# An attention rebuilt in split one-pass parts, with each row maximum ahead of the low parts in VectorE's program

## The chip, the cores and the metric

One NeuronCore of a Trainium2 chip runs one program. The metric is the device time of one execution in microseconds. Three executions of the kernel before took 1103.39, 1103.47 and 1104.02 us.

## What is computed

Three stages follow each other, all in fp32. The change touches the first.

1. Masked attention over 2 batches of 8 heads, 768 positions, 64 columns a head. `proj` has 6 columns; the signs of `q @ proj` and `k @ proj` make a bucket number for each position, and a query sees only the keys of its own bucket.
2. A feed-forward layer, `x @ w_in` (512 to 2048), gated by a sigmoid, then `@ w_out`.
3. A mixture of 8 experts: noisy logits, the two best experts of each of 1536 tokens, each expert 512 to 1024 to 512.

```python
mask = q_bucket[:, :, :, None] == k_bucket[:, :, None, :]
scores = scale * np.matmul(q, k.transpose(0, 1, 3, 2))
scores = np.where(mask, scores, -1000000000.0)
scores = scores - np.max(scores, axis=-1, keepdims=True)
attn = np.exp(scores)
attn = attn / (np.sum(attn, axis=-1, keepdims=True) + 1e-09)
return np.matmul(attn, v).astype(np.float32)
```

## The kernel before, in words

The five engines have a program each, written out by hand; an engine runs its own in order, and semaphores tie the programs together. A head has six blocks of 128 queries; here a block is called a unit, and there are 96. For precision a factor is split into a high part (rounded to the one-pass matmul type fp32r) and a low part (what is left).

**Preparation of a head** (`prepare`, L1025 to L1059, nine steps laid between the units of the head before it). SP loads q, k and v with positions on partitions (`load_qk`, `load_v`); POOL splits q and k (`split_qk`, L447); TensorE turns the parts by matmuls with an identity (L1020) and multiplies them with `proj` (L1045); VectorE makes mask bits of the signs (`mask_bits`, L755); TensorE turns the bits (L1057); ScalarE copies each bank from PSUM into QA, QB, KA, KB (`part`, L583). QB and KB hold a part of q or k and the mask bits below it, so that a score outside the bucket falls by 2^100.

**A unit u.** `scores` (L1061) is four matmuls of 384 columns into the PSUM pair SP[u % 2]; it waits for the exponential of u - 2. VectorE's `row_max` (L718) takes the maximum of 768 columns (L726) and four small steps make scale and bias of it. ScalarE's exponential (L594) writes ES and sums the rows. VectorE divides by the sum (`quotient`, L744). TensorE turns the unit with six transposes into PT (`turn`, L1073), ScalarE copies PT to PTS (`turned`, L586). For three units together `values` (L1081) multiplies the 64 columns of V with 384 columns of PTS for six key chunks, in fp32 (L1090; two instructions each); ScalarE and VectorE split the output O into XH and XL (L600, L751).

**Order on TensorE** (`head`, L1095): for each unit j the transposes of unit u - 2, the scores of unit u + 1, a preparation step, a third of a V product, and a second preparation step. Each engine unrolls the first two and the last two heads and loops over the pairs between them. In every head POOL also splits a slice of the first feed-forward weights.

**Behind the attention** two up products of the feed-forward stage (`up`, L1135) are laid between the last V products; then `block1` runs. Its first down product (L1155) needs the chain XH, sigmoid (L634), gate (L806), high part (L639), low part (L811). Of the second half of these weights SP starts the loads when the last V product is done; POOL splits them from then on.

Of the kernel before, what the change touches and what calls it, by code (L numbers as in the profile page):

```python
# [4 lines left out]
F32 = mybir.dt.float32  # L5
# [23 lines left out]
def build(nc, q, k, v, proj, w_in, w_out, w_gate, w_noise, noise, w1, w2, out, yr, ys):  # L29
    P = 128  # L30
    B, H, S, D = q.shape
    HEADS = B * H
    NB = proj.shape[1]
    QT = S // P
    GT = 3
    GQ = GT * P
    NG = QT // GT
    DM = H * D
# [20 lines left out]
    KM = D + 2 * NB  # L59
    PREP = 9  # L60
# [3 lines left out]
    BITS = P.bit_length() - 1  # L64

    ctx = ExitStack()
    with ctx:
# [24 lines left out]
        TQ = [sb(f"TQ{n}", [P, QT, 2 * D], F32R, room) for n in range(2)]  # L92
        TK = [sb(f"TK{n}", [P, QT, 2 * D], F32R, room) for n in range(2)]
        V = [sb(f"V{n}", [P, QT, D], F32, room) for n in range(2)]
        MT = [sb(f"MT{n}", [P, 2, QT, 2 * NB], BF16, room) for n in range(2)]
        QA = [sb(f"QA{n}", [P, S], F32R, room) for n in range(2)]
        QB = [sb(f"QB{n}", [P, S], F32R, room) for n in range(2)]
        KA = [sb(f"KA{n}", [P, S], F32R, room) for n in range(2)]
        KB = [sb(f"KB{n}", [P, S], F32R, room) for n in range(2)]
        PTS = [sb(f"PTS{n}", [P, QT, GQ], F32, room) for n in range(2)]  # L100
# [8 lines left out]
        room = ExitStack()  # L109
        XL = sb("XL", [P, DC, N], F32R, room)  # L110
# [14 lines left out]
        ES = sb("ES", [P, 2, 2, GQ], F32, room)  # L125
        QK = sb("QK", [P, 2, QT, D], F32, room)
        PJ = sb("PJ", [P, NB], F32, room)
        PJS = sb("PJS", [P, 2 * NB], F32R, room)
        BT = sb("BT", [P, 2 * QT, NB], F32, room)
        MX = sb("MX", [P, 2], F32, room)  # L130
        SC = sb("SC", [P, 2], F32, room)
        NBI = sb("NBI", [P, 2], F32, room)
        RS = sb("RS", [P, 2], F32, room)
        RIV = sb("RIV", [P, 2], F32, room)
# [36 lines left out]
        sb("room3", [P, 13 * DM], F32)  # L171
        NIL = sb("NIL", [P, 1], F32)
        ident = sb("ident", [P, P], F32)
        ident_b = sb("ident_b", [P, P], BF16)
        ident_r = sb("ident_r", [P, P], F32R)
# [22 lines left out]
        PT = pb("PT", [P, 2, BANK], room)  # L198
# [20 lines left out]
        idents_ready = sem("idents_ready")  # L219
        consts_ready = sem("consts_ready")  # L220
        proj_loaded = sem("proj_loaded")
        small_loaded = sem("small_loaded")
        qk_loaded = sem("qk_loaded")
        v_loaded = [sem(f"v_loaded{n}") for n in range(2)]
        q_high = sem("q_high")
        k_high = sem("k_high")
        tq_ready = sem("tq_ready")
        tk_ready = sem("tk_ready")
        prep_ready = sem("prep_ready")
        prep_act = sem("prep_act")  # L230
        prep_dve = sem("prep_dve")
        bits_step = sem("bits_step")
        low_bits = sem("low_bits")
        proj_high = sem("proj_high")
        s_ready = sem("s_ready")
        max_ready = sem("max_ready")
        scale_ready = sem("scale_ready")
        bias_ready = sem("bias_ready")
# [3 lines left out]
        p_ready = sem("p_ready")  # L242
        t_ready = sem("t_ready")
        pt_ready = sem("pt_ready")
        o_ready = sem("o_ready")
        x_high = sem("x_high")
        x_ready = sem("x_ready")
# [49 lines left out]
        gathered = [[sem(f"gathered{c}_{t}") for t in range(NT)] for c in range(TOPK)]  # L297
# [6 lines left out]
        q_v = q.rearrange("b h (p j) d -> (b h) p (j d)", p=P)  # L304
        k_v = k.rearrange("b h (p j) d -> (b h) p (j d)", p=P)
        v_v = v.rearrange("b h (p j) d -> (b h) p (j d)", p=P)
        out_v = out.rearrange("(b p j) d -> b p j d", b=B, p=P)
# [3 lines left out]
        def over_heads(engine, body, split=False):  # L311


            pairs = HEADS // 2
            for h in range(2):
                body(h, h, 0)
            bounds = [(1, pairs // 2), (pairs // 2, pairs - 1)] if split else [(1, pairs - 1)]
            for lo, hi in bounds:
                with engine.Fori(lo, hi) as pair:
                    for par in range(2):  # L320
                        body(pair * 2 + par, par, pair, lo // (pairs // 2))
            for h in range(HEADS - 2, HEADS):
                body(h, h % 2, pairs - 1)

        def inside(h, ahead):

            return not (isinstance(h, int) and h + ahead >= HEADS)

        def x_cols(xt, pair, s):

            batch, chunk = (pair // DC, pair % DC)
            return xt[:, :, :].rearrange("p c n -> p (c n)")[:, bass.ds(chunk * N + batch * S + s * GQ, GQ)]

        def pt_place(s, jq):

            return PTS[s][:, :, jq * P:(jq + 1) * P].rearrange("p (b c) n -> p b c n", b=2)


# [3 lines left out]

        def prep_bank(h, n):

            return O if isinstance(h, int) and h == 0 and n % 2 else PR
# [10 lines left out]
        def _(sp):  # L356
            def load_qk(h):

                at_least(sp, tq_ready, h)
                at_least(sp, tk_ready, h)  # L360
                sp.dma_start(QK[:, 0, :, :].rearrange("p j d -> p (j d)"), q_v[h]).then_inc(qk_loaded, 16)
                sp.dma_start(QK[:, 1, :, :].rearrange("p j d -> p (j d)"), k_v[h]).then_inc(qk_loaded, 16)

            def load_v(h, par):

                at_least(sp, o_ready, (h - 1) * NG)
                sp.dma_start(V[par][:, :, :].rearrange("p j d -> p (j d)"), v_v[h]).then_inc(v_loaded[par], 16)

# [11 lines left out]
            def head(h, par, pair, batch=None):  # L380
                if inside(h, 2):
                    load_qk(h + 2)
                if inside(h, 1):
                    load_v(h + 1, 1 - par)

            load_qk(0)
            load_v(0, 0)
            sp.dma_start(PJ[0:D, :], proj).then_inc(proj_loaded, 16)
            sp.dma_start(PJ[D:2 * D, :], proj).then_inc(proj_loaded, 16)
            load_qk(1)  # L390
            for n in range(CPE):
                load_chunk(0, n, w_in[:, 0:F], w_out, 0, 0)
            sp.dma_start(WG[:, :, 0:E], w_gate.rearrange("(c p) e -> p c e", p=P)).then_inc(small_loaded, 16)
            sp.dma_start(WG[:, :, E:2 * E], w_noise.rearrange("(c p) e -> p c e", p=P)).then_inc(small_loaded, 16)
            sp.dma_start(NZ[:, :, :].rearrange("p (b j) e -> p b (j e)", b=B),
                         noise.rearrange("(b p j) e -> p b (j e)", b=B, p=P)).then_inc(small_loaded, 16)
            over_heads(sp, head)


            sp.wait_ge(o_ready, HEADS * NG)  # L400
            for n in range(CPE):
                load_chunk(1, n, w_in[:, F:2 * F], w_out, 0, F)
            sp.wait_ge(zero_ready, 1)
# [19 lines left out]
            for t in range(NT):  # L423
                sp.wait_ge(gathered[1][t], 16)
                sp.dma_start(out_v[t // QT, :, t % QT, :], GA[:, t, :]).then_inc(out_stored, 16)
# [6 lines left out]
        def _(pool):  # L432
            pool.memset(ident[:, :], 0.0).then_inc(zeroed, 1)
            pool.memset(NIL[:, :], 0.0).then_inc(nil_ready, 1)
# [12 lines left out]
            def split_qk(h, par):  # L447

                wait_apart(pool, nil_ready, (qk_loaded, (h + 1) * 32), (prep_ready, (h - 1) * PREP))
                q_hi, k_hi = TQ[par][:, :, 0:D], TK[par][:, :, D:2 * D]  # L450
                high(q_hi, QK[:, 0, :, :], [QT, D], q_high)
                high(k_hi, QK[:, 1, :, :], [QT, D], k_high)
                pool.wait_ge(q_high, h + 1)
                pool.tensor_tensor(TQ[par][:, :, D:2 * D], QK[:, 0, :, :], q_hi.bitcast(F32), ALU.subtract)\
                    .then_inc(tq_ready, 1)
                pool.wait_ge(k_high, h + 1)
                pool.tensor_tensor(TK[par][:, :, 0:D], QK[:, 1, :, :], k_hi.bitcast(F32), ALU.subtract)\
                    .then_inc(tk_ready, 1)
# [15 lines left out]
            def head(h, par, pair, which=None):  # L474
                if which is None:
                    which = pair // SPP
                off = (pair - which * SPP) * SLICE
                if isinstance(h, int) and h == 0:
                    for n in range(CPE):
                        pool.wait_ge(raw_loaded[0][n], 16)  # L480

                if par == 0:
                    split_high(0, which, off, SLICE)
                else:
                    split_low(0, which, off, SLICE, pair)
                if inside(h, 2):
                    split_qk(h + 2, par)
# [867 lines left out]
```

## Time and profile before

| | us |
|---|---|
| median of three executions | 1103.47 |
| the profiled execution | 1102.11 |
| its span in the trace | 1099.9 |
| TensorE busy | 1039.6 (95%) |
| VectorE busy | 438.6 (40%) |
| ScalarE busy | 396.7 (36%) |
| POOL busy | 448.7 (41%) |

The span runs from the first to the last instruction; the time of an execution has some 2 us around it. PE is TensorE's matmuls, PEld its weight loads, DVE VectorE, ACT ScalarE, POOL GpSimd, SP SyncE. A matmul's duration reaches to the modelled end of its pipeline, so of matmuls that follow each other the distance of the starts is the cost of one. The granted clock is a share of 2.4 GHz. The slowest of these engines in a stage is not found from the whole span: the attention is the first third, the feed-forward stage the next quarter, the experts the rest.

### The profile page before, as it was taken

What the parts mean: (1) busy time and instruction counts of PE and PEld (TensorE: products, weight loads), DVE (VectorE), ACT (ScalarE), POOL (GpSimd) and SP (SyncE); (2) the same over time, 40 slices, a digit from 0 to 9 for tenths busy, and PEclk for the clock granted to TensorE, in tenths of its full rate; (3) what the DMA queues carried; (4) which work ended last, traced back from release to release, by engine and by line L of the source; (5) the groups of instructions that cost most, each with busy time, mean ns of one, the idle gap of its engine ahead of it and who ended that gap; (6) DMA issues with size and microseconds to landing.
All of it is one profiled execution on the core that took longest, in us unless ns stands there. A gap on an engine that the chain in (4) does not pass through costs nothing.

```text
span 1099.9 us, 16125 instructions
## 1 busy us (share of the span) xinstructions
PE 1039.6 (95%) x5377; PEld 809.4 (74%) x5377; DVE 438.6 (40%) x1029; ACT 396.7 (36%) x684; POOL 448.7 (41%) x225
## 2 busy tenths in 40 slices
PE   6999999999999999999999994699999999999993
PEld 5766667667666578888787884588888888888883
DVE  2676777677775522222232226422222222222211
ACT  3666666676766522221121122121222122211220
POOL 3422232223230065000000190798884948986415
PEclk9999999999999999999999997799999999999997
DMA  6000100010000083010001305229042241351419
GB/s 213 15 23 22 43 21 21 22 43 22 21 21 12 5 325 124 1 39 1 1 1 39 129 25 192 58 70 332 25 178 99 93 173 63 139 182 39 144 28 239
DMA packets 41377, 89.14 MB, mean 81 GB/s; under 512 B 4528, under 2 KB 10672, under 8 KB 41328
## 3 DMA queue, kind: packets, MB, share of 16 engines
q1 hardware_dynamic: 30112, 62.74, 16.2%
q0 software_dynamic: 5168, 14.42, 5.1%
q10 hardware_dynamic: 6048, 11.27, 2.7%
q8 instruction: 37, 0.61, 0.2%
q14 instruction: 12, 0.10, 0.0%
HBM read 65.88 MB, written 22.54 MB: 80 GB/s over the span
## 4 chain that ended last, share of the span: by engine, by line
PE 87%; issue 4%; DVE 3%; POOL 2%; ACT 2%; DMA 1%; POOLq 0%; SPq 0%; DVEq 0%; ACTq 0%
PE O L1090 12%; PE PT L1078 7%; PE H L1284 5%; PE H L1286 5%; PE H L1285 5%; PE Y L1305 4%; PE Y L1307 4%; PE Y L1306 4%; PE HP L1135 4%; PE HP L1137 4%; PE HP L1136 4%; PE PR L1020 4%; PE SP L1067 3%; PE YP L1155 3%; PE SP L1069 3%
## 5 line engine op out<-in xcount | busy, mean ns | idle before, releaser
L445 POOL TENSOR_TENSOR W<-RAW,NIL 128x2048 fp32r<-128x2048 f32 (+2 forms) x44 | 144.8, 3290 | 324.4 <-DMA RAW<-in_moe_w_dram 244.1
L468 POOL TENSOR_TENSOR W<-RAW,W 128x2048 fp32r<-128x2048 f32 (+2 forms) x44 | 184.8, 4200 | 2.9
L1090 PE MATMUL O<-PTS,V 128*64 128x384 f32 x384 | 143.8, 498 | 0.0
L726 DVE TENSOR_REDUCE MX<-SP 128x1 f32<-128x768 f32 x96 | 91.7, 955 | 39.1 <-PE SP L1069 37.5
L445 POOL TENSOR_TENSOR TQ<-QK,NIL 128x384 fp32r<-128x384 f32 x16 | 14.2, 885 | 218.7 <-DMA QK<-in_k_dram 209.5
L1284 PE MATMUL H<-W,TXH 128*128 x248 | 99.8, 403 | 1.8 <-DVE TXL L984 1.8
L588 ACT ACTIVATE PTS<-PT 128x768 f32<-128x768 f32 x96 | 77.8, 810 | 65.8 <-PE PT L1078 65.5
L1305 PE MATMUL Y<-W,THH 128*128 x248 | 99.4, 401 | 2.0 <-DVE THL L990 2.0
L806 DVE TENSOR_TENSOR HP<-HP,SG 128x512 f32<-128x512 f32 x48 | 33.5, 699 | 168.8 <-ACT SG L634 168.8
L694 ACT ACTIVATE THH<-TH 128x512 fp32r<-128x512 f32 x62 | 33.7, 596 | 178.3 <-DVE YSB L996 171.1
L1286 PE MATMUL H<-W,TXL 128*128 x248 | 97.2, 392 | 0.0
L1285 PE MATMUL H<-W,TXH 128*128 x248 | 97.2, 392 | 0.0
L1307 PE MATMUL Y<-W,THL 128*128 x248 | 96.9, 391 | 0.0
L1306 PE MATMUL Y<-W,THH 128*128 x248 | 96.4, 389 | 0.0
L594 ACT ACTIVATE ES<-SP,NBI,SC 128x768 f32<-128x768 f32 x96 | 94.3, 983 | 0.0
L634 ACT ACTIVATE SG<-HP 128x512 f32<-128x512 f32 x48 | 28.7, 598 | 177.4 <-PE HP L1137 177.4
L746 DVE TENSOR_SCALAR ES<-ES,RIV 128x768 f32<-128x768 f32 x96 | 86.2, 898 | 0.3
L1078 PE MATMUL PT<-ident,ES 128*128 128x128 f32 x576 | 85.2, 285 | 0.0
L1078 PEld LDWEIGHTS PT<-ident,ES 128*128 128x128 f32 x576 | 62.8, 143 | 25.3 <-issue 21.7
L1090 PEld LDWEIGHTS O<-PTS,V 128*64 128x64 f32 x384 | 44.9, 136 | 47.9 <-issue 42.5
L984 DVE TENSOR_TENSOR TXL<-TX,TXH 128x512 fp32r<-128x512 f32 x31 | 21.4, 691 | 140.5 <-ACT TXH L684 140.5
L1067 PE MATMUL SP<-KA,QA 128*128 128x384 f32 x192 | 76.0, 396 | 0.6 <-ACT KB L583 0.6
(196 smaller groups left out, 1965.5 us busy)
## 6 DMA issues: line engine op xcount, KB each, us to landing
RAW<-in_moe_w_dram SPq DMA_DIRECT2D x32, 1024.0 KB, 9.7
result_slots<-ZERO SPq DMA_DIRECT2D x1, 7936.0 KB, 32.1
result_slots<-YSB ACTq DMA_DIRECT2D x31, 256.0 KB, 2.1
RAW<-in_moe_w_in_dram SPq DMA_DIRECT2D x4, 1024.0 KB, 8.9
RAW<-in_moe_w_out_dram SPq DMA_DIRECT2D x4, 1024.0 KB, 13.4
QK<-in_q_dram SPq DMA_DIRECT2D x16, 192.0 KB, 2.5
QK<-in_k_dram SPq DMA_DIRECT2D x16, 192.0 KB, 2.7
V<-in_v_dram SPq DMA_DIRECT2D x16, 192.0 KB, 2.3
```

What stands on the lines that cost most here:

```text
L445: pool.tensor_tensor(out, src, nil.to_broadcast(shape), ALU.add).then_inc(done, 1)
L468: pool.tensor_tensor(W[:, bass.ds(part + WPART + off, size)], RAW[slot * 2 + which][:, bass.ds(off, size)], W[:, bass.ds(part + off, size) ...
L594: act.activation(ES[:, ub, :, :], SP[ub][:, :, 0:GQ], ACT.Exp, bias=NBI[:, ub:ub + 1], scale=SC[:, ub:ub + 1], accum_out=RS[:, ub:ub + 1]) ...
L1067: pe.matmul(SP[ub][:, s, 0:GQ], QA[par][:, j * P:(j + 1) * P], KA[par][:, cols], start=True, stop=False)
L1078: last = pe.transpose(PT[:, c // GT, (c % GT) * P:(c % GT + 1) * P], ES[:, ub, c // GT, (c % GT) * P:(c % GT + 1) * P], ident[:, :])
L1090: last = pe.matmul(O[par * D:par * D + D, 0:GQ], V[par][:, c, :], PTS[s][:, c, :], start=(c == 0), stop=(c == QT - 1))
L1284: pe.matmul(hp, TXH[:, d, :], wh, start=(d == 0), stop=False)
L1285: pe.matmul(hp, TXH[:, d, :], wl, start=False, stop=False)
L1286: last = pe.matmul(hp, TXL[:, d, :], wh, start=False, stop=(d == DC - 1))
L1305: pe.matmul(Y2[:, :], THH[:, c, :], wh, start=(c == 0), stop=False)
L1306: pe.matmul(Y2[:, :], THH[:, c, :], wl, start=False, stop=False)
L1307: last = pe.matmul(Y2[:, :], THL[:, c, :], wh, start=False, stop=(c == FC - 1))
```

## The change

The host lays q and k out with the columns of two heads (a pair) on 128 partitions and positions along them, and v with positions on partitions, so nothing is turned for the scores. POOL scales q and splits q, k and v for whole pairs; the first pair is split on VectorE. Per pair TensorE multiplies the parts with `proj` (`bits`, twelve matmuls of 384 columns), VectorE makes bits, TensorE spreads them over 64 bucket rows (`one_hot`, four matmuls of 384 columns), ScalarE and VectorE make the masks OHQ and OHK of them, and SP copies the parts and the masks to their partitions in QA, KA, QB and KB: sixteen DMAs of 64 rows of 3 KB a pair.

A unit keeps its four score matmuls, now with 128 rows each. The maximum comes out negated and is the exponential's bias at once. The quotient goes. The six transposes of a unit fill banks of four, three banks for two units, in turn PT[0] and PT[1]; ScalarE copies each bank to PHI (`p_high`), VectorE subtracts that from the bank and writes PLO (`p_low`), which frees the bank. For two units `values` multiplies V's high and low parts, side by side as 128 weight columns, with 256 columns of PHI and of PLO, in one pass each; the two halves of O are added by ScalarE (`o_other`) and VectorE (`o_add`) into XT. The row sums' reciprocals are spread by TensorE (`spread`, twelve small fp32 products a pair), VectorE multiplies XT with them (`x_scaled`), ScalarE makes XH and POOL XL.

In VectorE's program of a period tau the maximum of unit tau + 2 stands ahead of the low parts of unit tau - 1. Tokens stand in natural order from here on. The second gathers at the end wait once for all first ones. Nothing else of the feed-forward and expert stages changes. The core of the diff:

```diff
@@ sync
+            def place(dst, to, src, at, done):
+                sp.dma_start(dst[to, :].bitcast(F32), src[at, :].bitcast(F32)).then_inc(done, 16)
+
+            def parts_a(p):
+                sp.wait_ge(q_low, p + 1)
+                sp.wait_ge(k_low, p + 1)
+                at_least(sp, s_ready, 2 * QT * p - QT)
+                place(QA[0], A, QHI, A, asm_a)
...
+            def masks_a(p):
+                sp.wait_ge(ohq_ready, 2 * (p + 1))
+                place(QB[0], C, OHQ, C, asm_a)
+                sp.wait_ge(ohk_ready, 2 * (p + 1))
+                place(KB[0], C, OHK, C, asm_a)
+
+            def all_b(p):
+                at_least(sp, s_ready, 2 * QT * p)
+                place(QA[1], C, QHI, C, asm_b)
...
+            for p in range(PAIRS):
+                parts_a(p)
+                if p:
+                    load_v(p)
+                if p + 1 < PAIRS:
+                    load_q(p + 1)
+                masks_a(p)
+                all_b(p)
+                if p + 1 < PAIRS:
+                    load_k(p + 1)
...
@@ scalar
+            for tau in range(-1, UNITS + 6):
+                if tau >= 4 and tau % 2 == 0 and (tau - 4) // 2 < STEPS_A:
+                    o_other((tau - 4) // 2)
+                if tau > 0 and tau // 12 + 1 < PAIRS and tau % 12 in (6, 7):
+                    one_hot_q((tau // 12 + 1) * 2 + tau % 12 - 6, PR)
+                if tau + 1 < UNITS:
+                    exps(tau + 1)
+                if 0 <= tau < UNITS:
+                    for n in groups(tau):
+                        p_high(n)
+                if tau >= 16 and tau % 12 in (4, 5):
+                    out_high((tau - 16) // 12, tau % 12 - 4)
@@ vector
-            def quotient(u, ub):
-                dve.wait_ge(rinv_ready, u + 1)
-                dve.tensor_scalar(ES[:, ub, :, :], ES[:, ub, :, :], RIV[:, ub:ub + 1], None, ALU.mult)\
-                   .then_inc(p_ready, 1)
+            def row_max(u):
+                dve.wait_ge(s_ready, u + 1)
+                dve.reduce_max(NMX[:, u:u + 1], SP[u % 2][:, :, 0:HALF], mybir.AxisListType.XY, negate=True)\
+                   .then_inc(max_ready, 1)
+
+            def p_low(n):
+                dve.wait_ge(ph_ready, n + 1)
+                dve.tensor_tensor(group(PLO, n), PT[n % 2][:, :], group(PHI, n).bitcast(F32), ALU.subtract)\
+                   .then_inc(pl_ready, 1)
...
+            for tau in range(-2, UNITS + 5):
+                p1 = tau // 12 + 1
+                if tau > 0 and p1 < PAIRS and tau % 12 == 5:
+                    bits(2 * p1, PR)
+                if tau >= 15 and tau % 12 in (3, 4):
+                    x_scaled((tau - 15) // 12, tau % 12 - 3)
+                if tau + 2 < UNITS:
+                    row_max(tau + 2)
+                if 0 < tau <= UNITS:
+                    for n in groups(tau - 1):
+                        p_low(n)
+                if tau >= 4 and tau % 2 == 0 and (tau - 4) // 2 < STEPS_A:
+                    o_add((tau - 4) // 2)
...
@@ tensor
-            def turn(u, ub):
-                pe.wait_ge(p_ready, u + 1)
-                at_least(pe, pt_ready, u)
...
+            def turn(u):
+                g = u // 2
+                parts = ((3 * g + 1, 0, 2, 2, None), (3 * g + 2, 2, 6, 0, 3 * g + 1)) if u % 2 else \
+                        ((3 * g, 0, 4, 0, 3 * g - 1), (3 * g + 1, 4, 6, 0, 3 * g))
+                pe.wait_ge(e_ready, u + 1)
+                for n, lo, hi, at, free in parts:
+                    if free:
+                        at_least(pe, pl_ready, free)
+                    for c in range(lo, hi):
+                        col = (at + c - lo) * P
+                        last = pe.transpose(PT[n % 2][:, col:col + P], ES[u % 2][:, c * P:(c + 1) * P], ident[:, :])
+                    last.then_inc(t_ready, 1)
+
+            def values(g, lo, hi):
+                h = g // NG
+                if lo == 0:
+                    at_least(pe, o_sum, g)
+                    pe.wait_ge(v_low, h + 1)
+                    pe.wait_ge(pl_ready, 3 * g + 2)
+                for c in range(lo, hi):
+                    if c == 2:
+                        pe.wait_ge(pl_ready, 3 * g + 3)
+                    for parts in (PHI, PLO):
+                        last = pe.matmul(O[:, 0:SQ].rearrange("p (t n) -> p t n", t=2), VS[h % 2][:, c, :],
+                                         parts[g % 2][:, :, c, :], start=(c == 0 and parts is PHI),
+                                         stop=(c == QT - 1 and parts is PLO))
+                if hi == QT:
+                    last.then_inc(av_done, 1)
...
+            def period(tau):
+                p1 = tau // 12 + 1
+                ahead = tau > 0 and p1 < PAIRS
+                if tau + 2 < UNITS:
+                    scores(tau + 2)
+                if 0 <= tau < UNITS:
+                    turn(tau)
+                if ahead and tau % 12 == 5:
+                    pr_turn(bits_ready, 2 * p1 + 2)
+                    bits(p1, 1, PR)
+                if ahead and tau % 12 in (6, 7):
+                    n = tau % 12 - 6
+                    pr_turn(ohk_ready, 2 * p1 + n + 1)
+                    one_hot(p1, n, 1, PR)
+                g = (tau - 2) // 2
+                if tau >= 2 and g < STEPS_A:
+                    if tau % 2:
+                        values(g, 3, QT)
                     else:
+                        values(g, 0, 3)
...
+                if tau >= 14 and tau % 12 in (2, 3):
+                    spread((tau - 14) // 12, tau % 12 - 2)
```

## Rows read from the trace of the kernel before

**Rows 1.** The page, part 4: the chain that ended last, by engine.

```profile
PE 87%; issue 4%; DVE 3%; POOL 2%; ACT 2%; DMA 1%; POOLq 0%; SPq 0%; DVEq 0%; ACTq 0%
```

**Rows 2.** Windows: busy us and instructions of each engine, granted clock, DMA share, GB/s.

```profile
200.00:250.00 50.00, 50.00 (x290) 33.89 (x289) 35.70 (x96) 34.56 (x63) 13.39 (x13) 1.00 0.11 35
```

**Rows 3.** The chain in order of time: start us, us, what.

```profile
211.18 1.24 PE PR L1045 x12
...
212.42 1.43 PE O L1090 x4
...
233.59 1.24 PE PR L1045 x12
```

**Rows 4.** Timeline of TensorE, two units: start us, us, instruction.

```profile
213.78 0.87 PE L1078 MATMUL PT<-ident,ES 128*128 128x128 f32 x6
...
214.41 0.42 PE L1067 MATMUL SP<-KA,QA 128*128 128x384 f32 x1
...
215.03 0.34 PE L1069 MATMUL SP<-KB,QB 76*128 76x384 f32 x1
...
215.21 0.34 PE L1020 MATMUL PR<-ident_r,TQ 128*64 128x128 f32 x3
...
226.23 0.45 PE L1020 MATMUL PR<-ident_r,TQ 128*128 128x128 f32 x3
...
226.61 1.50 PE L1090 MATMUL O<-PTS,V 128*64 128x384 f32 x4
```

**Rows 5.** Timeline of VectorE in the same unit.

```profile
215.41 0.96 DVE L726 TENSOR_REDUCE MX<-SP 128x1 f32<-128x768 f32 x1
```

**Rows 6.** Timeline of the feed-forward stage: TensorE goes on after VectorE.

```profile
663.50 0.69 DVE L811 TENSOR_TENSOR GL<-HP,GH 128x512 fp32r<-128x512 f32 x1 [0.66 <-ACT GH L639]
...
664.25 0.50 PE L1155 MATMUL YP<-W,GH 128*128 128x512 f32 x1
...
664.59 0.39 PE L1156 MATMUL YP<-W,GH 128*128 128x512 f32 x1
...
664.82 0.40 PE L1157 MATMUL YP<-W,GL 128*128 128x512 f32 x1
```

**Rows 7.** Groups by line and shape: xcount | busy us, mean ns | idle before.

```profile
L594 ACT ACTIVATE ES<-SP,NBI,SC 128x768 f32<-128x768 f32 x96 | 94.3, 983 | 0.0
...
L684 ACT ACTIVATE TXH<-TX 128x512 fp32r<-128x512 f32 x31 | 18.4, 593 | 17.8 <-PE TX L1268 17.8
...
L751 DVE TENSOR_TENSOR XL<-O,XH 64x384 f32 x24 | 13.3, 555 | 15.8 <-ACT XH L600 15.0 <-issue 0.8
```

**Rows 8.** The chain in order of time: four fp32 logit products.

```profile
488.94 1.07 PE LP L1175 x8
```

**Rows 9.** Timeline of the first head.

```profile
18.93 0.69 PE L1067 MATMUL SP<-KA,QA 128*128 128x384 f32 x1 [0.58 <-ACT KB L583]
...
20.61 0.96 DVE L726 TENSOR_REDUCE MX<-SP 128x1 f32<-128x768 f32 x1 [6.16 <-PE SP L1069]
...
32.46 1.14 PEld L1078 LDWEIGHTS PT<-ident,ES 128*128 128x128 f32 x6
```

**Rows 10.** Timeline of the end of the attention.

```profile
387.72 0.49 ACT L600 ACTIVATE XH<-O 64x384 fp32r<-64x384 f32 x1 [6.03 <-PE O L1090]
...
392.35 0.47 PE L1155 MATMUL YP<-W,GH 128*128 128x512 f32 x1 [1.74 <-DVE GL L811]
```

**Rows 11.** Timeline of TensorE ahead of the routing, and near the end.

```profile
668.86 3.68 PE L1228 MATMUL LP<-WG,YTE 128*128 128x16 f32 x32
...
1079.23 0.49 PE L1305 MATMUL Y<-W,THH 128*128 x1 [2.02 <-DVE THL L990]
```

**Rows 12.** Windows of 1 us: busy us of each engine, granted clock, DMA share, GB/s.

```profile
672.00:673.00 1.00, 0.54 (x5) 0.43 (x4) 0.34 (x2) 0.00 (x0) 0.00 (x0) 0.66 0.94 326
```

**Rows 13.** The page, part 6: weight loads, KB each, us to landing.

```profile
RAW<-in_moe_w_dram SPq DMA_DIRECT2D x32, 1024.0 KB, 9.7
```

**Rows 14.** Groups by line and shape: a low part on POOL.

```profile
L454 POOL TENSOR_TENSOR TQ<-QK,TQ 128x384 fp32r<-128x384 f32 x16 | 16.5, 1032 | 0.0
```

More of the change, by code:

```diff
@@ L58, in build @@
     FAR = 2.0 ** 100
[L59 to L60 removed]
+    ROWS = 4 * NB
     BANK = 512
@@ L301, in build @@
         block = ctx.enter_context(nc.Block())
[L304 to L307, printed above, removed]
+        out_v = out.rearrange("(t p) d -> t p d", p=P)
         yr_t = yr.rearrange("(t p) d -> p t d", p=P)
         ys_t = ys.rearrange("(t p) d -> t p d", p=P)
[L311 to L336, printed above, removed]
+        def x_cols(xt, g):
+            h, s = divmod(g, NG)
+            batch, chunk = divmod(h // 2, DC)
+            return xt[own(h), chunk, batch * S + s * SQ:batch * S + (s + 1) * SQ]
@@ L393, in _ @@
[L393 to L401, printed above, removed]
+            load_q(0)
@@ new lines, in _ @@
+            act.wait_ge(pop_ready, 2)
+            for m in range(2):
+                one_hot_q(m, PT[m])
+            for tau in range(-1, UNITS + 6):
[10 more added lines that the diff above has]
+                    out_high((tau - 16) // 12, tau % 12 - 4)
@@ L1115, in _, with pr_turn, bits @@
-            pe.wait_ge(ident_ready, 1)
-            pe.wait_ge(idents_ready, 3)
-            for n in range(PREP):
-                prepare(0, 0, n)
-            scores(0, 0, 0, 0, 0)
-            over_heads(pe, head)
+            last_use = [None]
+            def pr_turn(sem, value):
+                if last_use[0]:
+                    pe.wait_ge(*last_use[0])
+                last_use[0] = (sem, value)
+            def bits(p, n, bank):
+                pe.wait_ge(q_low, p + 1)
+                pe.wait_ge(k_low, p + 1)
+                cols = half_cols(n)
+                to = bank[0:ROWS, 0:HALF]
+                for i, (parts, at) in enumerate(((QHI, 0), (QHI, 2), (QLO, 0), (KHI, 1), (KHI, 3), (KLO, 1))):
+                    last = pe.matmul(to, PS[:, at, :], parts[:, cols], start=(i == 0), stop=(i == 5))
+                last.then_inc(bits_psum, 1)
@@ new lines, in spread @@
+            def spread(p, i):
+                pe.wait_ge(rinv_ready, 2 * p + 2)
+                pr_turn(x_ready, 2 * p + i + 1)
+                for n, j in enumerate((range(4), range(4, 6))[i]):
+                    for h in (2 * p, 2 * p + 1):
+                        u = h * QT + j
+                        last = pe.matmul(PR[own(h), n * P:(n + 1) * P], RIV[:, u:u + 1].to_broadcast([P, D]), ident[:, :],
+                                         start=True, stop=True)
+                last.then_inc(r_psum, 1)
@@ L1123, in w_at @@
+            for tau in range(-2, UNITS):
+                period(tau)
             def w_at(half, which, low, off, size):
```

682 lines of the change are left out of this document (366 added, 316 removed).

## The prediction

> **What bounds the kernel now.** I read the chain of waits first. It lies on TensorE for 87% of the span [rows 1]. The windows say the same of the attention: from 200 to 250 us TensorE is busy for all 50 us, VectorE for 35.70 and ScalarE for 34.56 [rows 2]. Along the chain, the twelve projection products of one head begin at 211.18 us and those of the next at 233.59 [rows 3]: a head takes 22.41 us, a row block of 128 queries (a "unit", six in a head) 3.735 us. TensorE's program is therefore the clock of the attention, and 96 units take 359 us. The largest item in it is the product with V: 1.43 us for two of a group's six key chunks [rows 3], that is 24 x 0.717 = 17.2 us for two heads, nearly 40% of them. Scores start at 18.93 us [rows 9], and the first down product of the next stage at 392.35 us [rows 10].
>
> **The pieces at TensorE's high clock.** In the timeline of a unit the six transposes start at 213.78, the four score matmuls at 214.41, and what follows them at 215.21 [rows 4]. So a transpose costs 0.105 us, the scores 0.80, and a matmul with 384 columns 0.18. The new V product takes its moving operand in one pass, as the scores do, with 256 columns and 128 weight columns. No row has that shape. Three matmuls with 128 columns take 226.61 - 226.23 = 0.38, so 0.127 each [rows 4], and one with 512 columns 0.23 [rows 6]. The price lies between 0.127 and 0.18; from 0.18 at 384 and 0.23 at 512 it goes down by 0.05 for each 128 columns, so I take **0.13**. Six of them stand in a period: 0.78 us, against 1.43 for a unit before. Were that all, the change would win.
>
> **The loop that the change closes.** In TensorE's new program a period tau issues scores(tau+2), then turn(tau), then half a V product. turn(tau) needs a PSUM bank which only VectorE's low part of the previous unit frees, and VectorE's program has row_max(tau+2) ahead of that low part. So the bank waits for a maximum, and the maximum waits for scores which TensorE has issued only just before. Nothing of TensorE's stands between scores and turn to fill that time, and behind the stalled transposes are queued the V products, the mask products and the next scores. Each period then is a round trip, counted from its first score:
>
> The last score starts at 0.62 and the maximum 0.38 later (215.03 to 215.41) [rows 4, 5]: 1.00. The maximum takes 0.96 [rows 5]: 1.96. The low part of 128x512 takes 0.69 [rows 6]: 2.65. TensorE goes on 0.06 after such an end (663.50 + 0.69 = 664.19, then 664.25), and the second matmul comes 0.34 after the first where the next one comes 0.23 after [rows 6], so a restart costs 0.06 + 0.11 = 0.17: 2.82. Four transposes: 3.24.
>
> In an odd period the V product follows: 4.02. In an even one the last two transposes need a second low part, 2.65 + 0.69 = 3.34, and the V product needs the sum of the two halves of O behind it on VectorE: 64x384 takes 0.555 and 128x512 0.69, so 64x256 some 0.42, up to 3.76; with 0.17 and 0.78 that is 4.71 [rows 6, 7]. The transposes end at 3.72 and lie within this. Two periods make **8.73 us, 4.37 a unit**, where a whole unit with its preparation takes 3.735 now.
>
> ScalarE stays inside: per two units two exponentials (0.98 each), three copies (0.59 each) and a small one, some 4.3 of 8.73 us [rows 7]; each high part is copied in the period before its low part. The removed quotient and the small VectorE steps gain nothing, since VectorE was not the bound.
>
> **Preparation, per two heads.** The old transposes, bits and mask transposes go. New on TensorE are twelve bit products and four mask products with 384 columns, 16 x 0.18 = 2.9 us; twelve fp32 products that spread the reciprocals, taken as two instructions each, at 0.125 apiece (0.105 by the transposes, 0.134 by the logits' eight in 1.07 us [rows 8]), 3.0 us; and some 0.5 us in which the shared PSUM bank goes back and forth. That is **6.4 us**, and it adds to the round trips, because it too stands behind the stalled transposes. Bounds: 5 and 8.
>
> What SP and POOL do lies beside this. Sixteen copies between partitions, 192 KB each, replace ScalarE's copies. For one head they are issued when the scores that read the old copy are done, and the next pair's bits want the K split behind them some seven periods, 30 us, later. At 9.7 us for 1 MB [rows 13] eight copies take 14 us; the K load after them, 384 KB, some 4 at the same rate; and POOL's two passes of 768 columns 4 us, by 1.03 for 384 [rows 13, 14]: 22 of 30 us. Should that cover fail, every microsecond late is paid eight times.
>
> **The sum.** Loads, splits and masks up to the first score: the proj load and VectorE's five passes end near 10.6 us, twelve bit products at the low clock add 4, masks and their copy 6; an estimate, of which I take 20.5 (18.9 to 25). The first period starts when its first exponential is done, 3.8 us later: 24.3. The 48 double periods take 419; the first and the last lack a part (-6); at the low clock the first five are longer (+7); seven preparations 45: 489.3. Behind them stand two up products of twelve matmuls (5.4), the last V product (1.6) and the last spread (3.0). Then the last scaling (0.8) and the chain from XH to the first down product, 387.72 to 392.35 = 4.63 [rows 10], which an up product covered in part and now nothing covers: 504.7. That is 112 us later than 392.35. The feed-forward and expert stages keep their instructions; tokens lie in natural order now, which changes addresses only. The profiled execution took 1102.11 us over a span of 1099.9, 0.1% under the median of 1103.47; 1102.1 + 112 = 1214, on the median **1215 us**.
>
> **Rivals.**
> *The clock falls.* At the start the score matmuls follow each other at the low level, 1.2 GHz (the maximum starts 1.68 us after the first score, not 1.00), and six weight loads of a turn take 1.14 us [rows 9]. The view of the granted clock shows 1.00 there and misses this. Later the granted clock fell within the microsecond from 672 (a mean of 0.66 in it), after 3.68 us in which TensorE had only 16-column matmuls; a wait of 2.02 us at 1077 to 1079 did not lower it [rows 11, 12]. In the new loop TensorE waits 1.7 to 1.9 us in each period, shorter than the longest wait that was survived, but every 4 us. At the low level a period is 1.68 + 0.96 + 0.69 + 0.2, four transposes at 0.19, six V matmuls at 0.24: 5.7 odd, 6.1 even; preparation 10.7. That is 23 us more for two heads: 1400 us if all of the attention ran so, about 1307 if half did. Against it speaks that V products and scores run without a gap, and that preparation makes longer dense stretches. The Trainium skill (TensorE: Matmul & The Clock Gate, A second HAM failure mode: psum-queue depth-cycling) tells of a kernel whose short waits between groups of matmuls made the clock swing between its levels. By that rule half of the stage would be low and the time 1307; no row here shows such a swing, and by the survived wait it would be 1215.
>
> *VectorE stays off the loop, and it is faster.* Place: the wait of turn() for the low part. If the maximum and the low part (1.65 us) were over before TensorE came to the transposes, the bound would be TensorE's own work: 0.80 + 0.63 + 0.78 + 6.4/12 = 2.74 us a unit, 263 us for 96 in place of 458, so 1215 - 195 = 1020 us. It decides from the point at which TensorE has some 2 us of other work between a unit's scores and the transposes; the program has none there, so it gets 3 in 100.
>
> *The copies between partitions land late.* If they ran at half the rate of the weight loads, 22 us would become 36 and a pair would stand 6 us: 1263.
>
> **How the numbers follow.** The round trip at the high clock has 0.52, a clock that falls for a part of the stage 0.36, late copies or a longer preparation 0.09, VectorE off the loop 0.03. The first case by itself spans 1185 (preparation 5, a quicker restart, 4.2 a unit) to 1250 (V matmuls at 0.18 add 30 us). Its own end below and two thirds of the stage at the low clock above make the range, 1183 to 1335. A difference under 0.2% can't be told from none here. Only the second rival is faster (0.03); no change would need two errors that cancel (0.01).
>
> **What would show it.** The profile after should show row maxima that begin 0.4 us after the last score and low parts right behind them; transposes whose wait ends with VectorE's low part, 1.7 us in each period; TensorE busy well under all of the time; and two units in 8.5 to 9 us away from the preparation. The prediction is wrong if TensorE's waits in the attention end with ScalarE or a DMA, if matmuls of 384 columns follow at 0.32 late in it, or if two units take under 7 us.

## The result, and the profile after

Over four runs the changed kernel takes 1221.85 us (1209.29 to 1225.33), beside 1103.43 us (1102.41 to 1104.02) for the kernel before on the same chip: 1.1054 of its time, 95% interval 1.0971 to 1.1137. It is slower by 118 us. The profiled execution is the shortest of the four, 1209.29 us with a span of 1207.5.

The chain that ended last has a different make-up: TensorE's 87% [rows 1] are 78, and VectorE's 3% are 13.

```profile
PE 78%; DVE 13%; issue 4%; ACT 2%; POOL 1%; DMA 1%; SPq 0%; POOLq 0%; DVEq 0%; ACTq 0%
```

The windows over the attention (busy us and instructions of TensorE, weight loads, VectorE, ScalarE, POOL; granted clock; DMA share; GB/s) answer to [rows 2]:

```profile
50.00:100.00 50.00, 34.39 (x181) 27.22 (x179) 23.74 (x38) 20.85 (x42) 15.20 (x11) 0.80 0.21 50
100.00:200.00 100.00, 66.21 (x411) 51.87 (x412) 52.81 (x82) 47.12 (x94) 27.89 (x22) 0.95 0.38 97
200.00:300.00 100.00, 70.46 (x379) 55.50 (x378) 46.33 (x75) 40.94 (x83) 25.73 (x20) 0.81 0.30 76
300.00:400.00 100.00, 64.97 (x428) 51.22 (x429) 54.42 (x82) 47.37 (x95) 33.76 (x25) 0.98 0.34 81
400.00:475.00 75.00, 50.74 (x283) 41.16 (x280) 35.64 (x58) 33.84 (x68) 10.58 (x9) 0.84 0.21 55
```

No engine is full any more. TensorE, which was busy for all of the window of [rows 2], is busy for about two thirds; VectorE and ScalarE for about half. That is what engines that wait for each other in turn would show. The clock column shows a second thing: it was 1.00 [rows 2] and is now between 0.80 and 0.98.

The waits from 100 to 450 us (engine, line, what it waited for: us, times, longest) say who waits for whom:

```profile
ACT PHI L704 <- PE PT L1189: 171.5, 105, 3.5
PE PT L1189 <- DVE PLO L847: 115.2, 73, 1.7
...
DVE NMX L842 <- PE SP L1175: 103.9, 69, 3.8
```

TensorE's transposes wait for VectorE's low part, and VectorE's maximum, which stands ahead of that low part, waits for TensorE's scores: a ring. ScalarE's high part waits for TensorE's transposes, but the low part that needs it comes a period later, so ScalarE follows the ring and does not hold it up. The timeline (start us, us, instruction) shows one turn of the ring, an even period and the odd one behind it:

```profile
301.00 0.34 PE L1174 MATMUL SP<-KA,QA 128*128 128x384 f32 x1
...
301.54 0.34 PE L1175 MATMUL SP<-KB,QB 128*128 128x384 f32 x1
...
301.91 0.96 DVE L842 TENSOR_REDUCE NMX<-SP 128x1 f32<-128x768 f32 x1 [1.00 <-PE SP L1175]
302.79 1.28 DVE L847 TENSOR_TENSOR PLO<-PT,PHI 128x512 fp32r<-128x512 f32 x2
303.62 0.95 PE L1189 MATMUL PT<-ident,ES 128*128 128x128 f32 x6 [1.74 <-DVE PLO L847]
303.98 0.41 DVE L854 TENSOR_TENSOR XT<-O,TBF 64x256 f32<-64x256 f32 x1
304.44 0.39 PE L1203 MATMUL O<-PHI,VS 128*128 128x256 f32 x1
...
305.26 0.34 PE L1174 MATMUL SP<-KA,QA 128*128 128x384 f32 x1
...
306.17 0.96 DVE L842 TENSOR_REDUCE NMX<-SP 128x1 f32<-128x768 f32 x1 [1.78 <-PE SP L1175]
307.05 0.68 DVE L847 TENSOR_TENSOR PLO<-PT,PHI 128x512 fp32r<-128x512 f32 x1
...
307.78 0.66 PE L1189 MATMUL PT<-ident,ES 128*128 128x128 f32 x4 [1.43 <-DVE PLO L847]
...
308.99 0.34 PE L1174 MATMUL SP<-KA,QA 128*128 128x384 f32 x1
```

The even period lasts from 301.00 to 305.26, 4.26 us, the odd one 3.73: 7.99 us for two units; the same distance elsewhere at the high clock is up to 8.24.

The pairs of heads show the clock. The larger part of each pair's spread of the reciprocals is one entry in TensorE's timeline, of sixteen instructions (a second entry holds the other eight):

```profile
208.43 1.98 PE L1216 MATMUL PR<-ident,RIV 128*64 128x128 f32 x16
...
272.96 1.98 PE L1216 MATMUL PR<-ident,RIV 128*64 128x128 f32 x16
...
329.83 1.09 PE L1216 MATMUL PR<-ident,RIV 128*64 128x128 f32 x16
...
385.24 1.09 PE L1216 MATMUL PR<-ident,RIV 128*64 128x128 f32 x16
```

The same sixteen instructions take 1.98 us in some pairs and 1.09 in others, and the pairs take 64.5, 56.9 and 55.4 us. The end of the attention, which answers to [rows 10], is here:

```profile
495.85 0.76 PE L1299 MATMUL YP<-W,GH 128*128 128x512 f32 x1 [5.05 <-DVE GL L935]
```

The first down product starts at 495.85 in place of 392.35, 103.5 us later. The rest takes 1207.5 - 495.85 = 711.7 us, where it took 707.6: from this first product to 501 us the starts lie 0.43 us apart, not 0.23, which for twelve products makes 2.4 of the 4 us.

### The profile page after: what moved, and what is told of

The parts are those of the page before. It is cut to its first block, busy times and chain, and to the rows that moved or that the text cites. A ratio compares the mean times of both kernels' runs of the same rounds, so it can differ in the third digit from the quotient of the medians.

```text
span 1207.5 us, 14833 instructions
## 1 busy us (share of the span) xinstructions
PE 994.1 (82%) x5123; PEld 811.5 (67%) x5123; DVE 424.6 (35%) x706; ACT 359.4 (30%) x653; POOL 488.0 (40%) x248
## 4 chain that ended last, share of the span: by engine, by line
PE 78%; DVE 13%; issue 4%; ACT 2%; POOL 1%; DMA 1%; SPq 0%; POOLq 0%; DVEq 0%; ACTq 0%
PE O L1203 7%; PE PT L1189 7%; DVE PLO L847 5%; PE H L1428 5%; PE H L1429 5%; PE H L1430 5%; PE Y L1451 4%; PE Y L1449 4%; PE Y L1450 4%; DVE NMX L842 4%; PE SP L1174 4%; PE HP L1279 4%; PE HP L1281 4%; PE HP L1280 4%; PE SP L1175 3%
## 5 line engine op out<-in xcount | busy, mean ns | idle before, releaser
L532 POOL TENSOR_TENSOR W<-RAW,NIL 128x2048 fp32r<-128x2048 f32 (+1 forms) x44 | 144.9, 3293 | 251.4 <-DMA RAW<-in_w_dram 251.3
L573 POOL TENSOR_TENSOR W<-RAW,W 128x2048 fp32r<-128x2048 f32 (+1 forms) x44 | 184.5, 4194 | 3.5
L704 ACT ACTIVATE PHI<-PT 128x512 fp32r<-128x512 f32 x144 | 86.0, 597 | 223.2 <-PE PT L1189 223.2
L842 DVE TENSOR_REDUCE NMX<-SP 128x1 f32<-128x768 f32 x96 | 91.9, 958 | 154.6 <-PE SP L1175 154.4
L847 DVE TENSOR_TENSOR PLO<-PT,PHI 128x512 fp32r<-128x512 f32 x144 | 94.2, 682 | 2.5 <-ACT PHI L704 2.3
L1203 PE MATMUL O<-PHI,VS 128*128 128x256 f32 x288 | 91.8, 342 | 0.4
L696 ACT ACTIVATE ES<-SP,NMX 128x768 f32<-128x768 f32 x96 | 86.1, 897 | 9.8 <-DVE NMX L842 8.8
L1203 PE MATMUL O<-PLO,VS 128*128 128x256 f32 x288 | 83.2, 312 | 0.0
L1299 PE MATMUL YP<-W,GH 128*128 128x512 f32 x192 | 76.0, 396 | 5.1 <-DVE GL L935 5.1
L1279 PE MATMUL HP<-XH,W 128*128 128x512 f32 x192 | 76.4, 398 | 0.0
```

What stands on the lines that cost most here:

```text
L532: pool.tensor_tensor(out, src, nil.to_broadcast(shape), ALU.add).then_inc(done, 1)
L573: pool.tensor_tensor(W[:, bass.ds(part + WPART + off, size)], RAW[slot * 2 + which][:, bass.ds(off, size)], W[:, bass.ds(part + off, size) ...
L842: dve.reduce_max(NMX[:, u:u + 1], SP[u % 2][:, :, 0:HALF], mybir.AxisListType.XY, negate=True)\
L847: dve.tensor_tensor(group(PLO, n), PT[n % 2][:, :], group(PHI, n).bitcast(F32), ALU.subtract)\
L1203: last = pe.matmul(O[:, 0:SQ].rearrange("p (t n) -> p t n", t=2), VS[h % 2][:, c, :], parts[g % 2][:, :, c, :], start=(c == 0 and parts is ...
```

## The experiments

The theory: TensorE and VectorE run one ring (scores, maximum, low part, transposes, V product), which closes because the maximum stands ahead of the low parts; the clock is a smaller loss on top. The rivals: the clock alone; TensorE's own work; late copies. Each run was timed beside the kernel before on its own chip (medians 1101.6 to 1103.4 us). Three dots stand for lines that are not shown, and the declarations of new tensors are not shown either.

### The low parts first

```diff
+                if 0 < tau <= UNITS:
+                    for n in groups(tau - 1):
+                        p_low(n)
                 if tau + 2 < UNITS:
                     row_max(tau + 2)
-                if 0 < tau <= UNITS:
-                    for n in groups(tau - 1):
-                        p_low(n)
```

> VectorE's program of a period has the low parts first and the maximum of two units later behind them; nothing else differs. Theory (round trip through VectorE): the transposes no longer wait for a maximum, since the high part that a low part needs was copied in the period before. What is left in a period is TensorE's own work: scores 0.80, six transposes 0.63, six V matmuls at 0.117 = 0.70, and a twelfth of some 7 us of preparation = 0.58, together 2.7 us a unit where the changed kernel takes 4.0 and its preparation. 96 units take about 260 us and the whole about 1010 to 1050 us, faster than the kernel before; VectorE, busy 2.4 us a unit, then has little room. The wait of the transposes for a low part falls from 115 us in the attention to under 30. Rival (the clock alone, or another wait, makes the change slow and the order does not matter): 1180 to 1225 us, as the changed kernel or with its low-clock stretches taken out.

Measured: 1050.84 us, 0.9535 of the kernel before (0.9519 to 0.9551). Two statements of VectorE's program, exchanged, are worth 171 us and turn the change from a loss into a gain. The 171 us hold the clock's share too, since the granted clock is 1.00 in this version from 50 to 300 us. The time came out just above the expected span of 1010 to 1050, and the waits from 50 to 300 us say why:

```profile
PE O L1203 <- DVE XT L854: 30.4, 40, 0.9
...
PE PT L1189 <- DVE PLO L847: 5.4, 18, 0.3
```

The wait of the transposes has all but gone. A new one stands behind it, of the V product for the sum of the two halves of O, which comes behind the maximum in VectorE's period:

```profile
149.95 1.28 DVE L847 TENSOR_TENSOR PLO<-PT,PHI 128x512 fp32r<-128x512 f32 x2
...
151.15 0.95 DVE L842 TENSOR_REDUCE NMX<-SP 128x1 f32<-128x768 f32 x1
...
152.01 0.40 DVE L854 TENSOR_TENSOR XT<-O,TBF 64x256 f32<-64x256 f32 x1
...
152.47 0.39 PE L1203 MATMUL O<-PHI,VS 128*128 128x256 f32 x1 [0.74 <-DVE XT L854]
```

### The maximum twice

```diff
                 dve.wait_ge(s_ready, u + 1)
+                dve.reduce_max(SCR[:, u:u + 1], SP[u % 2][:, :, 0:HALF], mybir.AxisListType.XY, negate=True)
                 dve.reduce_max(NMX[:, u:u + 1], SP[u % 2][:, :, 0:HALF], mybir.AxisListType.XY, negate=True)\
```

> VectorE takes each unit's maximum twice, first into a scratch column that nothing reads. Theory (the maximum lies on the round trip): each of some 94 periods grows by the 0.92 to 0.96 us of a maximum, 88 us in all, so about 1310 us, a little more if the longer wait also lowers the granted clock; the transposes' wait for a low part grows by about 85 us. Rival (VectorE has room, something else sets the period): within 15 us of the changed kernel's 1222.

Measured: 1382.99 us, 161 more than the changed kernel. VectorE, busy half of the time, has no room at all where the maximum stands, so that rival falls; but the price is 1.7 us a maximum, not 0.96. The window of the stretch shows a granted clock of 0.67, where the changed kernel had 0.89 (the second row, from 50 to 475 us):

```profile
50.00:550.00 500.00, 324.08 (x1429) 262.71 (x1428) 237.74 (x353) 160.10 (x319) 103.21 (x78) 0.67 0.23 56
```

```profile
50.00:475.00 425.00, 286.77 (x1676) 226.96 (x1674) 212.94 (x334) 190.12 (x380) 113.17 (x86) 0.89 0.30 75
```

### TensorE's wait filled

```diff
                     scores(tau + 2)
+                    if tau >= 2 and tau % 2:
+                        for _ in range(11):
+                            pe.matmul(O[:, SQ:2 * SQ], DUM[:, 0:P], DUM[:, :], start=False, stop=False)
+                    if tau >= 8 and tau % 12 in (0, 2, 8, 10):
+                        pe.wait_ge(*last_use[0])
+                        for _ in range(11):
+                            pe.matmul(PR[:, 0:SQ], DUM[:, 0:P], DUM[:, :], start=True, stop=True)
```

> TensorE gets eleven bf16 matmuls with 256 columns (about 1.3 us at the high clock) between the scores and the transposes, in odd periods and in four even ones of twelve, into columns that nothing reads; the sums of the attention are as they were. Theory (the round trip sets the period, and the granted clock loses something on top of it): the matmuls stand in a wait of 1.4 to 1.7 us and cost nothing; the granted clock of the stretch from 50 to 475 us rises from 0.89 towards 1.00, which takes out about a fifth of the stretch at low clock: 1180 to 1200 us. Rival 1 (the clock is not lowered by these waits): 1210 to 1225 us with the clock still near 0.89. Rival 2 (TensorE's own work is the bound): 1.3 us in some 64 periods, 80 us more, 1300 us.

Measured: 1187.57 us, 34 less than the changed kernel, with more work in it. Busy time of TensorE rose to 87% of the stretch and the granted clock to 0.96:

```profile
50.00:450.00 400.00, 349.03 (x2439) 275.10 (x2439) 213.51 (x331) 187.84 (x375) 113.50 (x86) 0.96 0.32 80
```

Some 800 matmuls that nobody needs add no time, so TensorE's own work is not the bound; and what they give back, 34 of the 118 us, is a part of the loss that was the clock's. It need not be all of that share, since 0.96 is not 1.00. The other 84 remain with the clock nearly full: the clock alone does not explain the change.

### The maximum twice, with the wait filled

The two edits above together, with nineteen matmuls for eleven.

> The maximum twice, as before, and nineteen matmuls with 256 columns that nothing reads (2.2 us) in TensorE's wait of the odd periods and of four even ones of twelve. The second maximum alone added 161 us, where its own 94 x 0.96 us are 90. Theory (the other 71 us are the granted clock, which fell from 0.89 to 0.67 in the stretch): with the wait filled the clock stays over 0.9, and the second maximum costs its own time, 1188 + 90 = 1278 us, 1260 to 1300. Rival (a maximum on the loop costs 1.7 us a period by some other wait): 1188 + 161 = 1349 us with the clock up.

Measured: 1287.02 us, 99 more than the filled version with one maximum. The granted clock was 0.93:

```profile
50.00:500.00 450.00, 394.50 (x2775) 315.47 (x2774) 256.77 (x381) 170.88 (x341) 104.89 (x80) 0.93 0.27 67
```

So of the 161 us of the second maximum some 99 are its own time on the ring (94 x 0.96 = 90, with a clock slightly lower than in the other filled version) and 62 the clock.

### The V product in the wait

```diff
...
                     scores(tau + 2)
+                gv = (tau - 3) // 2
+                if tau >= 3 and gv < STEPS_A:
+                    if tau % 2:
+                        values(gv, 0, 3)
+                    else:
+                        values(gv, 3, QT)
                 if 0 <= tau < UNITS:
                     turn(tau)
...
-                g = (tau - 2) // 2
-                if tau >= 2 and g < STEPS_A:
-                    if tau % 2:
-                        values(g, 3, QT)
-                    else:
-                        values(g, 0, 3)
```

ScalarE's part of the edit, the copy of the other half of O behind the exponential, is not shown.

> The maximum stays ahead of the low parts. TensorE's halves of the V product go one period later and stand between a unit's scores and its transposes (ScalarE's copy of the other half of O goes behind the exponential). Theory (the loop runs from the scores through the maximum and the low part to the transposes, and whatever stands behind the transposes is added to it): the 0.70 us of V matmuls now lie in the wait, and the sum of the two halves of O no longer stands between the transposes and the V product of an even period. Counted from the first score an odd period ends with its transposes at 2.9 us in place of 3.7, an even one at 3.4 in place of 4.3: 6.35 us for two units in place of 8.0, 1.65 us less in each of 47 double periods, 78 us: about 1145 us, down to 1115 if the shorter waits also keep the granted clock up. It stays slower than the kernel before, since scores, maximum, low part and four transposes still follow one another. Rival (the maximum's place costs something else than this chain, or the V product was not on it): 1200 to 1225 us.

Measured: 1115.72 us, 1.0116 of the kernel before (1.0099 to 1.0133), the lower end of the span. Two units of its timeline:

```profile
299.93 0.42 PE L1174 MATMUL SP<-KA,QA 128*128 128x384 f32 x1
...
300.72 0.28 PE L1203 MATMUL O<-PHI,VS 128*128 128x256 f32 x1
...
302.65 0.66 PE L1189 MATMUL PT<-ident,ES 128*128 128x128 f32 x4 [0.84 <-DVE PLO L847]
303.06 0.42 PE L1174 MATMUL SP<-KA,QA 128*128 128x384 f32 x1
...
305.75 0.94 PE L1189 MATMUL PT<-ident,ES 128*128 128x128 f32 x6 [1.03 <-DVE PLO L847]
...
306.45 0.42 PE L1174 MATMUL SP<-KA,QA 128*128 128x384 f32 x1
```

They take 6.52 us (6.35 expected, 8.0 before this edit), TensorE's wait is down to 0.8 to 1.0, and the granted clock from 50 to 380 us is 0.97. The ring with the V product taken out is nearly as long as the sum of its parts says, and it alone, at nearly the full clock, still makes the kernel 1.2% slower than the one before. Of the 106 us that the edit takes off, 47 x 1.5 = 70 are the shorter periods; the rest goes with the clock, which is 0.97 in place of 0.89.

### Low parts, sum, maximum

```diff
-                if tau + 2 < UNITS:
-                    row_max(tau + 2)
                 if 0 < tau <= UNITS:
                     for n in groups(tau - 1):
                         p_low(n)
                 if tau >= 4 and tau % 2 == 0 and (tau - 4) // 2 < STEPS_A:
                     o_add((tau - 4) // 2)
+                if tau + 2 < UNITS:
+                    row_max(tau + 2)
```

> VectorE's period has the low parts first, then the sum of the two halves of O, then the maximum. With the low parts alone moved ahead, the V product of an even period waited for that sum, which stood behind the maximum: sum at 152.01, V product at 152.47, low parts over at 151.23. Theory: the sum comes some 0.8 us earlier in each of 47 even periods and the V product with it: 1051 - 35 = about 1015 us, down to 1000. Rival (the maximum, and with it the exponential, comes later by the sum's 0.4 us and the scores then wait for their bank): 1040 to 1055 us.

Measured: **1013.11 us, 0.9187 of the kernel before** (0.9172 to 0.9202). The window and one turn of its timeline:

```profile
50.00:285.00 235.00, 228.08 (x1634) 194.59 (x1633) 196.31 (x324) 181.39 (x370) 110.60 (x84) 1.00 0.55 137
```

```profile
181.90 0.34 PE L1174 MATMUL SP<-KA,QA 128*128 128x384 f32 x1
...
182.60 0.90 PE L1189 MATMUL PT<-ident,ES 128*128 128x128 f32 x6
182.92 0.41 DVE L854 TENSOR_TENSOR XT<-O,TBF 64x256 f32<-64x256 f32 x1
183.25 0.94 DVE L842 TENSOR_REDUCE NMX<-SP 128x1 f32<-128x768 f32 x1
...
184.20 0.34 PE L1174 MATMUL SP<-KA,QA 128*128 128x384 f32 x1
```

The transposes follow the scores with no wait, and the next scores come 2.30 us after these, at a granted clock of 1.00. TensorE is busy for 228 of 235 us: it is the bound again, as in the kernel before, with less to do.

### Both orders of VectorE with the V product in the wait

First the version just shown together with the V product's edit; then the same with the low parts, the maximum and the sum in this order.

> Low parts, sum, maximum in VectorE's order, and the V product one period later between scores and transposes. In the version with the order alone TensorE is busy 48.4 of 50 us in the attention, with 0.1 to 0.5 us waits for a low part or an exponential in some periods. Theory (TensorE's own work is the bound by then): only those waits can go, 16 us in 50 to 300 us at most: 1000 to 1013 us. Rival (the V product one period later makes the copies of the high parts wait for their buffer, or the sum of the halves come late): 1015 to 1040 us.

Measured: 1036.85 us; the theory missed, and the rival held. The waits from 50 to 300 us show the sum waiting for ScalarE's copy of a product that TensorE has only just ended, with the maximum queued behind it and the exponential behind that:

```profile
DVE XT L854 <- ACT TBF L711: 25.3, 43, 1.3
ACT ES L696 <- DVE NMX L842: 24.9, 36, 0.9
```

A part of the loss goes with the clock, which was 0.93 to 1.00 in the windows of this stretch.

> As the run before it, but VectorE's order is low parts, maximum, sum: with the V product one period later, the sum of the two halves of O comes from a product that TensorE ends in the same period, and ahead of the maximum it held VectorE up for 25.3 us in 43 waits. Theory (it was this wait that cost 24 us): behind the maximum the sum finds its input there and nobody needs it before the next period: 1000 to 1015 us, as low as the best version or a little lower. Rival (the V product one period later costs by itself): 1030 to 1050 us.

Measured: 1013.58 us, 0.9193 (0.9168 to 0.9218). With the sum behind the maximum the loss is gone, and the time is that of the best version within what a measurement tells. So the sum goes ahead of the maximum where its input is a period old, and behind it where the input is new.

## Why the prediction was right, and where two errors met

**The loop.** The mechanism was right in each link. Maxima start 0.37 us after the last score (301.54 to 301.91; 0.38 predicted), low parts right behind them, and the transposes' wait ends with VectorE's low part. Taking the maximum off the ring gives 171 us with the clock back at 1.00, a second one adds 99 at a comparable clock, and the V product taken out of it gives 1.5 us for two units.

**Its size was too large.** "8.73 us per two units" measured 7.99 to 8.24. The terms, counted from the first score: the maximum starts at 0.91 (1.00 predicted); the low part at 1.79 (1.96), since it starts 0.88 after the maximum, whose entry of 0.96 reaches over the next one's start; the transposes of an odd period at 2.52 (2.82), where a low part of 0.68 and a restart of 0.05 stand for 0.69 and 0.17; the next scores at 3.73 (4.02). In an even period the V product starts at 3.44 (3.93: the sum of the halves over at 3.76, and the restart), and six V matmuls follow at 0.12, not 0.13. With 8.1 us in the middle, 0.63 us in 48 double periods is 30 us. Of the signs that the prediction named, two units of 8.5 to 9 us did not come at the high clock, but they stayed far over the 7 us that would have spoken against the loop.

**The preparation was a little too large.** Its price has to be read where the clock is full. In the filled version the spreads of three pairs start at these times:

```profile
313.93 1.09 PE L1219 MATMUL PR<-ident,RIV 128*64 128x128 f32 x16
...
369.42 1.09 PE L1219 MATMUL PR<-ident,RIV 128*64 128x128 f32 x16
...
423.55 1.09 PE L1219 MATMUL PR<-ident,RIV 128*64 128x128 f32 x16
```

```profile
350.00:400.00 50.00, 43.18 (x314) 33.72 (x312) 28.02 (x45) 23.80 (x49) 16.48 (x12) 1.00 0.28 66
```

The pair from 369.42 on takes 54.1 us, at a granted clock of 1.00. The five pairs before it take 55.2 to 56.6 us, and each holds a stretch at a lower clock. Six double periods of 8.1 are 48.6, which leaves 5.5 us against 6.4 predicted: 6 us for seven pairs. The spread was priced at 3.0 and takes 1.75 (1.09 and 0.66); the sixteen products at 0.18 take the 2.9 of the prediction, so some 0.9 us lie between the products, where half a microsecond was allowed. How that divides among the turns of the shared bank was not measured.

**The clock.** The forecast was for the high clock all through, with the falling clock as a rival of 0.36. That rival came true in part: the granted clock was 0.89 over the attention, and the sign named for it came too, scores that follow each other at 0.32 us late in the attention (455.87, 456.19). With two levels that is some 22% of the stretch at the lower one, where the rival's 1307 us stood for half. This profile is of the shortest run; the mean clock over the whole span was 0.929 in it and 0.912 to 0.919 in the other three, so these spent more time at the lower level. The step that failed is the argument that a wait of 2.02 us had been survived [rows 11], so the shorter ones of the loop would be too. The wait, from 1077.2 to 1079.2 us, did leave the granted clock at 1.00 (third number from the end):

```profile
1076.00:1078.00 2.00, 1.21 (x10) 0.88 (x8) 0.75 (x1) 0.45 (x1) 1.70 (x2) 1.00 1.06 228
1078.00:1080.00 2.00, 0.77 (x3) 0.69 (x4) 1.29 (x2) 0.64 (x2) 1.70 (x2) 1.00 1.09 258
```

But one wait in a dense stretch is not a wait in every period. The changed kernel shows swings in neighbouring windows, 0.81 and then 0.98. The rule of the Trainium skill (TensorE: Matmul & The Clock Gate, A second HAM failure mode: psum-queue depth-cycling) tells of such swings where TensorE idles briefly and often between groups of matmuls, and this trace agrees. The share of one half, which the prediction put down to that rule, is not in it; it was the prediction's own estimate, and about twice too large, as the next lines show.

So 1215 us was met by 1222 because two errors cancelled. The sum with the measured terms is 1215 - 30 - 6 = 1179 us for the changed kernel at the full clock, an estimate from the periods and pairs above. The clock then puts some 43 us on it at the median, where the rival had 92 for half of the stage. The filled version, at 1187.57, agrees: it got 34 of the 43 back and still has low stretches. The sign, the mechanism and the range were right; the middle was in part luck.

**The rivals that fell.** Late copies: a POOL split waits for a transfer (75.0 us in six times from 50 to 475), beside the ring, but TensorE does not. All of its waits from 25 to 488 us are one group:

```profile
PE PT L1189 <- DVE PLO L847: 146.8, 95, 1.7
```

VectorE off the loop: it is not so in the changed kernel, but its price, 2.74 us a unit and 1020 us, is close to what a reordered VectorE gives: the best version's pairs are 33.66 us apart (197.59 to 231.25), 2.81 a unit, and it takes 1013 us. The prediction put its place at the transposes and asked for 2 us of other work on TensorE ahead of them. The other way, a VectorE that does the low part first, needs none. The rebuilt attention as such gains 90 us; the order in which VectorE does its work costs 209, the clock's share included.

```profile
197.59 1.09 PE L1216 MATMUL PR<-ident,RIV 128*64 128x128 f32 x16
...
231.25 1.09 PE L1216 MATMUL PR<-ident,RIV 128*64 128x128 f32 x16
```

## What to carry to other kernels

In an engine's program put first the step whose input is a period old and whose output another engine waits for now, and last the step whose input that engine is only just making. The reverse order ties two engines into a ring, in which neither is full (here TensorE 67% and VectorE 50% busy) and a microsecond on the ring counts in full; the busy shares do not say which engine to speed up, but waits that point at each other do. To size such a ring, add the distances between starts in the timeline, not the durations of the entries, and look whether its waits also lower TensorE's clock.

## What the runs showed of the hardware

- Waits shorter than the 2.02 us that the clock survived alone [rows 11] came with a lower clock where they came in each period, and filling them raised it from 0.89 to 0.96. The granted clock of the attention was 0.67 with waits of 2.1 to 2.6 us a period, 0.89 with 1.2 to 1.7, and 0.97 mostly with 0.6 to 1.0. It was 1.00 with the low parts first (40 waits of up to 0.9 us and 18 of up to 0.3 from 50 to 300 us) and in the best version (21 waits, of at most 0.4, from 50 to 285).
- Work that nobody needs made the kernel faster: some 800 matmuls in the wait took 34 us off the time.
- The changed kernel's four runs spread by 16 us (1209.29 to 1225.33), with mean granted clocks over the whole span of 0.929 in the shortest and 0.912 in the longest. The runs of the other versions spread by 1.1 to 6.0 us, also with the longest waits (1382.52 to 1385.26, the maximum twice), so the length of the waits alone does not make the spread. What does is not shown.
